# Attention and two MoE layers on one core: short chunk first, six score groups, chunk 0 left unnormalised until y

## The diff under test

The short chunk of 48 tokens a quarter becomes chunk 0, and all others follow with 128; the last chunk is a full one. The score groups start after chunk 1: six (five of 512 tokens a quarter and one of 384) in place of seven (six of 512 and one of 64), and they are made at the start of iterations 4g rather than 4g-2. Chunk 0 goes on with its exponentials unnormalised; the reciprocals of its sums are made in iteration 0, turned and broadcast by TensorE (`turn_scale`), and its y is multiplied by them at the start of iteration 1. The last two of G's four pieces are split, and the last is multiplied, inside iteration 0. In stage 1 the exponential of the last group, the weights, the mass fold and the additions of h change places. The warm-up has 14 transposes in place of 8.

```diff
+    SHORT = QTOK - (CHUNKS - 1) * SPAN
...
-    TAIL = 64
-    GROUPS2 = [(g * 4 * SPAN, WINDOW) for g in range(LAST)] + [(QTOK - TAIL, TAIL)]
+    FIRST2 = SHORT + SPAN
+    GROUPS2 = [(t, min(WINDOW, QTOK - t)) for t in range(FIRST2, QTOK, 4 * SPAN)]
+    STAGE2 = len(GROUPS2)
...
-    S2_AT = ((0, 9),) + tuple((4 * g - 2, 9) for g in range(1, GROUPS))
-    SCORES_AT = ((0, 10),) + tuple((4 * g - 2, 10) for g in range(1, GROUPS))
-    EXP_AT = ((0, 13),) + tuple((4 * g - 2, 14) for g in range(1, GROUPS))
-    NORM_AT = ((1, 2),) + tuple((4 * g - 1, 2) for g in range(1, GROUPS))
+    S2_AT = ((0, 13),) + tuple((4 * g, 9) for g in range(1, STAGE2))
+    SCORES_AT = ((0, 14),) + tuple((4 * g, 10) for g in range(1, STAGE2))
+    EXP_AT = ((1, 1),) + tuple((4 * g, 14) for g in range(1, STAGE2))
+    NORM_AT = tuple((4 * g + 1, 2) for g in range(STAGE2))
...
-    WARM_UP = 8
+    SCALE_TURN, SCALE_BANK = 11, 6
+    G_LAST, G_HI_STEP, G_SPLIT_STEP = 3, {2: 2, 3: 5}, {1: 0, 2: 3, 3: 6}
+    WARM_UP = 14
...
         def span(c):
-            return min(SPAN, QTOK - c * SPAN)
+            return SHORT if c == 0 else SPAN
+        def start(c):
+            return 0 if c == 0 else SHORT + (c - 1) * SPAN
...
             load_x(2)
+            load_x(3)
             sp.dma_start(w_in2_sb[:, :], w_in2).then_inc(w_in2_loaded, 16)
-            load_x(3)
             load_x(4)
+            load_x(5)
             sp.dma_start(w_out2_sb[:, :], w_out2).then_inc(w_out2_loaded, 16)
-            load_x(5)
...
-            turn_p1(0)
             for g in range(1, LAST):
                 for q in range(QUARTERS):
                     turn_x(g, q)
+                    if (g, q) == (1, 1):
+                        turn_p1(0)
...
             turn_p1(LAST)
-            partial_h(LAST - 1)
             pe.wait_ge(mass_steps, 2)
             nc.tensor.matmul(ps[:, STAT_BANK, MASS], fold[:, :], mass1[:, 0:1], start=True, stop=True).then_inc(mass_folded, 1)
+            partial_h(LAST - 1)
             partial_h(LAST)
...
             g_piece(0)
             g_piece(1)
+            turn_first(0)
             g_piece(2)
-            turn_first(0)
-            g_piece(3)
+            def turn_scale():
+                n = span(0)
+                pe.wait_ge(first_steps, first_done(1, 2))
+                for q in range(QUARTERS):
+                    last = nc.tensor.transpose(ps[:, SCALE_BANK, q * n:(q + 1) * n],
+                                               mass0[0:n, 0, 2, q:q + 1].broadcast_to([n, 128]), ident[0:n, 0:n])
+                last.then_inc(scale_turned, 1)
...
+                    if (i, p) == (0, G_LAST):
+                        g_piece(3)
+                    if (i, p) == (0, SCALE_TURN):
+                        turn_scale()
...
             for g in range(1, LAST):
                 exp1(g)
                 copy_x_odd(g)
+                if g == LAST - 1:
+                    exp1(LAST)
                 copy_p1(g)
-            exp1(LAST)
-            copy_x_odd(LAST)
             act.wait_ge(top_steps, 4)
             nc.scalar.activation(weights[:, :], peaks[:, :], ACT.Exp, bias=top[:, 1:2], scale=SCALE).then_inc(weights_ready, 1)
+            copy_x_odd(LAST)
...
             exp_first(0)
-            for j in range(3):
+            for j in range(2):
                 g_hi_piece(j)
             copy_first(0)
-            g_hi_piece(3)
...
-            for q in (0, 2):
-                copy_x_even(LAST, q)
+            copy_x_even(LAST, 0)
             dve.wait_ge(weights_ready, 1)
...
+            copy_x_even(LAST, 2)
...
-            for g in range(BY_ACT, 5):
-                add_h(g)
+            add_h(3)
...
-            add_h(5)
...
+            add_h(4)
+            add_h(5)
             add_h(6)
...
             shift_first(0)
-            weigh_first(0)
-            pack_first(0)
-            for j in range(PIECES):
-                g_piece(j)
+            dve.wait_ge(first_exp, 1)
+            pack_first(0, e0, 2)
+            g_piece(0)
...
+                        if i == 1:
+                            dve.wait_ge(y_ready, 1)
+                            dve.wait_ge(scale_copied, 1)
+                            nc.vector.tensor_tensor(out_sb[:, 0, 0:w], y, out_sb[:, 1, 0:w], ALU.mult).then_inc(y_scaled, 1)
+                            y = out_sb[:, 0, 0:w]
...
+                    for j in G_SPLIT_STEP:
+                        if (i, p) == (0, G_SPLIT_STEP[j]):
+                            g_piece(j)
+                    if (i, p) == (0, SCALE_TURN + 1):
+                        dve.wait_ge(scale_turned, 1)
+                        nc.vector.tensor_copy(out_sb[:, 1, 0:width(0)], ps[:, SCALE_BANK, 0:width(0)]).then_inc(scale_copied, 1)
                     if i == 0 and p == SECOND_AT:
+                        weigh_first(0, 4)
                         shift_first(1)
```

More of the change, by code:

```diff
@@ L41, in attention_moe_kernel @@
     WINDOW = 512
-    TAIL = 64
-    GROUPS2 = [(g * 4 * SPAN, WINDOW) for g in range(LAST)] + [(QTOK - TAIL, TAIL)]
-    assert (CHUNKS - 1) // 4 == LAST and 4 * SPAN <= WINDOW and (CHUNKS - 1) * SPAN >= QTOK - TAIL
+    FIRST2 = SHORT + SPAN
+    GROUPS2 = [(t, min(WINDOW, QTOK - t)) for t in range(FIRST2, QTOK, 4 * SPAN)]
+    STAGE2 = len(GROUPS2)
+    assert 4 * SPAN <= WINDOW and all(n % SQUARE == 0 for _, n in GROUPS2)
     LAG_OUT1, LAG_IN2, LAG_OUT2 = 3, 5, 8
@@ L83, in attention_moe_kernel @@
         early.close()
-        e_late = sb("e_late", [128, GROUPS - 2, WINDOW], fp32)
+        e_late = sb("e_late", [128, STAGE2 - 2, WINDOW], fp32)
         e_hi = sb("e_hi", [128, WINDOW], fp32r)
@@ L139, in attention_moe_kernel @@
         peak0 = sb("peak0", [SPAN, QUARTERS], fp32)
-        mass0 = sb("mass0", [SPAN, 3, QUARTERS], fp32)
-        peak2 = sb("peak2", [128, GROUPS, WINDOW // SQUARE], fp32)
+        mass0 = sb("mass0", [SPAN, 2, 3, QUARTERS], fp32)
+        peak2 = sb("peak2", [128, STAGE2, WINDOW // SQUARE], fp32)
         mass2 = sb("mass2", [128, 3, WINDOW // SQUARE], fp32)
@@ L175, in attention_moe_kernel @@
         first_ready, first_steps, first_exp = sem("first_ready"), sem("first_steps"), sem("first_exp")
+        scale_turned, scale_copied, y_scaled = sem("scale_turned"), sem("scale_copied"), sem("y_scaled")
         first_turned, first_stacked = sem("first_turned"), sem("first_stacked")
@@ L228, in out_parts @@
         def out_parts(c):
-            return (c * SPAN + span(c) - 1) // BLOCK - c * SPAN // BLOCK + 1
+            return (start(c) + span(c) - 1) // BLOCK - start(c) // BLOCK + 1
         def exists(chunk):
@@ L236, in since, with first_done @@
             return (i - begin[0]) * TILES + p - begin[1]
+        def first_done(c, step):
+            return 7 * c + step
         def stacks_before(c):
@@ L275, in _ @@
                     for part in range(out_parts(t)):
-                        b = t * SPAN // BLOCK + part
-                        begin, end = max(t * SPAN, b * BLOCK), min(t * SPAN + span(t), (b + 1) * BLOCK)
+                        b = start(t) // BLOCK + part
+                        begin, end = max(start(t), b * BLOCK), min(start(t) + span(t), (b + 1) * BLOCK)
                         sp.dma_start(out_chunks[b, :, :].rearrange("c (q n) -> c q n", q=QUARTERS)[:, :, begin - b * BLOCK:end - b * BLOCK],
-                                     out[:, :, begin - t * SPAN:end - t * SPAN]).then_inc(out_stored[t % 2], 16)
+                                     out[:, :, begin - start(t):end - start(t)]).then_inc(out_stored[t % 2], 16)
                 c = i + 1
                 if c >= 2 and exists(c):
-                    g = c // 4
-                    first = c * SPAN - GROUPS2[g][0]
+                    g = (c - 2) // 4
+                    first = start(c) - GROUPS2[g][0]
                     sp.wait_ge(stack_turned, 2 * (g + 1))
@@ L433, in first_scores @@
                 for q in range(QUARTERS):
-                    last = nc.tensor.matmul(ps[0:SPAN, FIRST_BANK[c], q * M:(q + 1) * M],
-                                            x_t_q[:, q, c * SPAN:(c + 1) * SPAN], h_t[:, 0:M], start=True, stop=True)
+                    last = nc.tensor.matmul(ps[0:span(c), FIRST_BANK[c], q * M:(q + 1) * M],
+                                            x_t_q[:, q, start(c):start(c) + span(c)], h_t[:, 0:M], start=True, stop=True)
                 last.then_inc(first_ready, 1)
             def turn_first(c):
-                pe.wait_ge(first_steps, 8 * (c + 1))
+                pe.wait_ge(first_steps, first_done(c, (4, 8)[c]))
                 for q in range(QUARTERS):
-                    last = nc.tensor.transpose(ps[:, TURN_BANK[c], q * SPAN:(q + 1) * SPAN],
-                                               pack[:, q, :, :].rearrange("p s m -> p (s m)"), ident[0:SPAN, 0:SPAN])
+                    last = nc.tensor.transpose(ps[:, TURN_BANK[c], q * span(c):(q + 1) * span(c)],
+                                               pack[0:span(c), q, :, :].rearrange("p s m -> p (s m)"),
```

(79 more changed lines are left out.)

## What the kernel has to compute

```python
def mab(q, kv):
    s = scale * (q @ kv.transpose(0, 2, 1))
    s = s - s.max(-1, keepdims=True)
    a = np.exp(s)
    a /= a.sum(-1, keepdims=True) + 1e-09
    return a @ kv
h = mab(I, x)                     # stage 1: 32 rows that summarise all tokens
x = mab(x, h)                     # stage 2
x = leaky(x @ w_in1) @ w_out1     # MoE 1, leaky(v) = max(0.01 v, v)
h2 = x @ w_in2
out = (h2 * sigmoid(1.702 * h2)) @ w_out2     # MoE 2
```

## The kernel as it stood

| | before |
|---|---|
| median of 3 (lowest to highest) | 954.20 us (953.92 to 955.69) |
| profiled execution: time / span | 953.78 / 951.7 us |
| granted TensorE clock, mean | 1.00 |
| PE busy | 942.2 us (99%), 4502 matmuls |
| DVE / ACT busy | 744.3 us (78%) / 680.1 us (71%) |
| chain that ended last | PE 96%, ACT 2%, DVE 1% |

### Its profile

How to read it: one execution, slowest core, us unless ns; L and a number is a source line. 1 busy time by engine, 2 the same in 40 slices (tenths; PEclk the granted TensorE clock), 3 DMA queues, 4 the chain that set the end, 5 groups by cost and what they waited for, 6 DMA issues and landing times.

```text
span 951.7 us, 12424 instructions
## 1 busy us (share of the span) xinstructions
PE 942.2 (99%) x4502; PEld 767.2 (81%) x4502; DVE 744.3 (78%) x1368; ACT 680.1 (71%) x1315; POOL 24.7 (3%) x43
## 2 busy tenths in 40 slices
PE   8999999999999999999999999999999999999998
PEld 6667788888788888878888878888878888888887
DVE  3679789777879777779778779877788877778774
ACT  4587686777687776777767777767768777768676
POOL 6400000000000000000000000000000000000000
PEclk9999999999999999999999999999999999999999
DMA  9200000000000000000000010010000000100000
GB/s 361 88 1 12 17 8 23 12 11 23 11 12 21 3 23 22 2 23 16 8 23 17 6 23 13 10 23 13 11 23 1 22 23 1 23 20 4 16 12 16
DMA packets 48060, 23.66 MB, mean 25 GB/s; under 512 B 32640, under 2 KB 47488, under 8 KB 47488
## 3 DMA queue, kind: packets, MB, share of 16 engines
q1 hardware_dynamic: 47568, 22.38, 8.4%
q10 hardware_dynamic: 432, 0.51, 0.2%
HBM read 10.60 MB, written 6.39 MB: 18 GB/s over the span
## 4 chain that ended last, share of the span: by engine, by line
PE 96%; ACT 2%; DVE 1%; DMA 0%; issue 0%; DVEq 0%; ACTq 0%
PE ps L506 10%; PE ps L526 9%; PE ps L509 9%; PE ps L507 9%; PE ps L527 9%; PE ps L530 9%; PE ps L467 9%; PE ps L465 9%; PE ps L464 9%; PE ps L484 9%; PE ps L344 1%; ACT leaky L612 1%; PE ps L428 1%; ACT relu_hi L611 1%; PE ps L354 1%; PE ps L375 1%
## 5 line engine op out<-in xcount | busy, mean ns | idle before, releaser
L632 ACT ACTIVATE gelu<-ps 128x512 f32<-128x512 f32 (+1 forms) x400 | 236.2, 591 | 241.0 <-PE ps L530 239.4
L814 DVE TENSOR_TENSOR gelu_lo<-gelu,gelu_hi 128x512 fp32r<-128x512 f32 (+1 forms) x400 | 270.6, 677 | 151.0 <-ACT gelu_hi L633 150.7
L803 DVE TENSOR_TENSOR relu_lo<-leaky,relu_hi 128x512 fp32r<-128x512 f32 (+1 forms) x400 | 271.4, 679 | 19.1 <-ACT leaky L612 6.0
L633 ACT ACTIVATE gelu_hi<-ps 128x512 fp32r<-128x512 f32 (+1 forms) x400 | 234.4, 586 | 0.0
L614 ACT ACTIVATE leaky<-ps 128x512 f32<-128x512 f32 (+1 forms) x379 | 226.8, 598 | 0.0
L801 DVE CAST relu_hi<-leaky 128x512 fp32r<-128x512 f32 (+1 forms) x379 | 155.2, 409 | 10.5 <-ACT leaky L614 10.5
L467 PE MATMUL ps<-relu_lo,w_out_hi 128*128 128x512 f32 (+1 forms) x400 | 155.2, 388 | 1.5 <-DVE relu_lo L803 1.5
L506 PE MATMUL ps<-gelu_hi,w_out_lo 128*128 128x512 f32 (+1 forms) x400 | 155.1, 388 | 0.0
L526 PE MATMUL ps<-y_hi,w_in_lo 128*128 128x512 f32 (+1 forms) x400 | 154.4, 386 | 0.5 <-ACT gelu_hi L633 0.5
L509 PE MATMUL ps<-gelu_lo,w_out_hi 128*128 128x512 f32 (+1 forms) x400 | 154.0, 385 | 0.0
L465 PE MATMUL ps<-relu_hi,w_out_hi 128*128 128x512 f32 (+1 forms) x400 | 153.9, 385 | 0.0
(11 more groups left out here) (112 smaller groups left out, 595.9 us busy)
## 6 DMA issues: line engine op xcount, KB each, us to landing
x_t<-x_transposed SPq DMA_DIRECT2D x5, 960.0 KB, 14.2
a_stack<-hi_t SPq DMA_DIRECT2D x176, 16.0 KB, 1.8
a_stack<-lo_t SPq DMA_DIRECT2D x176, 16.0 KB, 1.8
w_out_sb<-w_out SPq DMA_DIRECT2D x2, 1024.0 KB, 12.6
w_in_sb<-w_in SPq DMA_DIRECT2D x2, 1024.0 KB, 13.7
out_chunks<-out_sb SPq DMA_DIRECT2D x3, 240.0 KB, 2.7
out_chunks<-out_sb SPq DMA_DIRECT2D x3, 224.0 KB, 2.7
out_chunks<-out_sb SPq DMA_DIRECT2D x3, 208.0 KB, 2.7
```

Of the source, the lines that this page charges most:

```text
L803: nc.vector.tensor_tensor(relu_lo[:, p % DEPTH, 0:w], leaky[:, p % DEPTH, 0:w], relu_hi[:, p % DEPTH, 0:w].bitcast(fp32), ALU.subtract).th ...
L814: nc.vector.tensor_tensor(gelu_lo[:, f % DEPTH, 0:w], gelu[:, f % DEPTH, 0:w], gelu_hi[:, f % DEPTH, 0:w].bitcast(fp32), ALU.subtract).the ...
```

## Timing with the edit

The kernel now needs 0.88% more time.

The changed kernel takes 962.65 us (median of 6, 960.09 to 965.18) against 953.93 us for the kernel before: ratio 1.0088, 95% interval 1.0076 to 1.0099. It is 8.7 us slower. The profiled execution took 963.29 us, its span is 961.1 us, 9.4 us longer than before.

What follows compares the result with a forecast made beforehand. From about 96 us on TensorE was taken to set the time, so only the two ends could move: -3.0 before the first h1, -2.0 in the fill, +1.3 at the end, sum -3.7, so 950.5 us, range 947.5 to 953.0.

Steps and rivals of the forecast that it cites:

- the fill: 2 us won: From 46 to 96 us, 4.4 us are lost to ScalarE and VectorE; a 192-column chunk was to win back 2 us.
- 3.0 us less before the first h1: Start chain shortened (sums off it 1.07 us, turns and G 0.6, stage 1 and warm-up 0.7), score groups 0.6: 3.0 us less.
- 1.3 us for the end: At the end, the full last chunk lengthens last copy, activation, split, matmuls and store: 1.3 us more in all.
- The rival named for slower: VectorE paces iteration 1 and TensorE idles 5 us more, giving 957 us with the longer end; chance of slower 0.09.

## Looking back

### Why the prediction was wrong

The forecast was 950.5 us (947.5 to 953.0), 3.5 us faster; measured were 962.65 us, 8.7 us slower.

**The main cause is the transfer of chunk 2's weights, which came too late.** Sixteen transfers are issued one every 0.63 us once the first score group is done, so the last lands 11.4 us after the group (74.2 to 85.6 us). In the kernel before, iterations 0 and 1 lasted 48.6 us and this had just room, some 0.4 us (estimate, from a landing 1.8 us after its issue). With 192 columns in place of 512 in chunk 0, iteration 1 ends at about 82.2 us, but the steps of the group that release the transfer still stand in that iteration: the issues began 6.7 us earlier than before (74.2 against 81.0), the need came 10.5 us earlier (82.2 against 92.6). TensorE waited 3.4 us and then ran at the lower of its two clocks (1.2 GHz; granted 0.50 and 0.66 in the next two stretches of 2 us); the stretch from there to the end took 875.5 us, against 873.6 us without the wait, 1.9 us more. The Trainium skill, in TensorE: Matmul & The Clock Gate, section "HAM oscillation — how this bites in real kernels", tells of TensorE waiting for a DMA and starting the next tile at the lower clock. The trace agrees: a 3.4 us wait, then 0.50. With the weights taken from a source that is ready early the kernel took 956.49 us; with the first group moved three to four steps ahead and nothing left out, 956.19 us. That is 6.2 to 6.5 of the 8.7 us. In the trace of the first of these 5.3 us of it are the wait and the clock (iterations 0 and 1 took 40.4 in place of 44.0 us, the stretch behind them 873.8 in place of 875.5); the other 1.2 us are a first h1 that came earlier in that execution, which neither edit touches. The forecast never priced this transfer; its rows (start of issue, 0.63 us each, first use) stood in the trace of the kernel before and would have shown the margin.

**The step "the fill: 2 us won" failed in sign.** It reckoned that the matmul rate lost while the pipeline fills, 4.4 us between 46 and 96 us, would shrink with a narrow chunk. The work taken out of the fill does not go away, though: it stands at the end as a full last chunk. What the order of the chunks does by itself is read from two kernels in which TensorE does not wait for the transfer: all as changed but the narrow chunk last (953.88 us), and the narrow chunk first with the first group moved ahead (956.19 us). In their traces iterations 0 and 1 took 51.6 and 38.8 us, 12.8 us less with the narrow chunk first, and the stretch after chunk 2's first h1 858.6 and 873.6 us, 15.0 us more, 1.4 us of that for the longer last store and copies. So apart from the end the narrow chunk in the fill lost 0.8 us where 2 us were to be won.

**The step "3.0 us less before the first h1" was right in size and worth nothing in the end.** Of its 3.0 us, 0.6 were for the score groups and 2.4 for the start, and the first h1 came 2.4 us earlier. That the figure fits so well is partly luck: with the first group moved ahead and the same instructions in front, the first h1 stood at 40.38 in place of 41.62. But with the old chunk order and all the rest as changed, where the first h1 also came 2.5 us earlier, the kernel took 953.88 us, the time of the kernel before: iterations 0 and 1 took 51.6 us in place of 48.6. The last piece of G (1.02 us of TensorE) now lies there, and TensorE's waits (1.0 us for chunk 1's pack, 0.5 us each for y and gelu, 0.9 us others) sum to 2.9 us against 2.2 us before. That is 1.7 of the 3.0 us; where the other 1.3 us went was not traced. The matmul of G was moved behind the first h1, not removed. The saved score group shows only as 0.5 us of the rest (859.1 to 858.6), close to the 0.6 named.

**The step "1.3 us for the end" was right.** From the end of the last matmul to the end of the span it took 3.05 us before and 4.42 us after, 1.4 us more.

**The rival named for slower** (VectorE paces iteration 1, TensorE idles 5 us more, 957 us) had the right place and the wrong engine for most of it. VectorE was busy 11.1 of the 12 us from 64 to 76, but with only the transfer's wait taken away 5.3 us were gone, and moving five casts off VectorE as well shortened iterations 0 and 1 by only 0.6 us more.

The parts add up. The moved work cost 3.0 us, the wait 3.4, the lower clock behind it 1.9, the narrow chunk in the fill 0.8 and the longer end 1.4; a first fall of the clock, near 52 us, cost about 1.7 us (estimate: granted 0.95, 0.50 and 0.69 in the three stretches of 2 us from 50 to 56 us). Less the 2.4 us of the start and the 0.5 us of the score group, that is 9.3 us, where the span grew by 9.4 us.

What stays open: the four kernels without the late transfer are still 1.5 to 2.8 us slower than the kernel before, measured beside them at 953.87 and 954.37 us. Most of the spread between their executions goes with the clock: of 38 executions, the 18 with a mean granted clock of 0.999 or 1.000 took 953.99 to 956.79 us, median 955.2, the 8 with 0.996 or less 957.69 to 960.84 us (where in the others the clock fell is not on record, since one of each kernel was profiled). At the high clock only 0.8 to 1.3 us are left, no more than the 1.4 us of the longer end. Moving five casts off VectorE gave 955.85 us, too close to tell. What set off the first fall of the clock, near 52 us, was not found. A wait of TensorE of 1.2 to 1.3 us stood in front of it wherever it was seen, but one execution with such a wait had no fall.

### What to carry to other kernels

Before work is shortened or reordered at the front of a pipeline, list what has a fixed time of its own behind it (here a chain of DMA issues of 10 us), and compare its end with its first use: the margin, 0.4 us here, is what the shortening may take. Making the piece in the fill narrow moves its work to where the pipeline is full; compare both prices first (here 12.8 us saved in the fill against 15.0 us added behind it). An earlier start pays only if the work in front was removed: look whether it turns up a few microseconds later (here iterations 0 and 1 grew by 3.0 us). And when executions of one kernel differ, set their times beside their granted clocks before looking for another cause (here 955.2 us at the high clock, 957.7 us and more at 0.996 or less).

### What the runs showed of the hardware

A tiny VectorE operation on the start chain took 1.07 us in the changed kernel and 0.23 us in the kernel with the earlier group. In the first it began 0.23 us after a GpSimd subtraction and ended with it; in the second it began 0.1 us ahead of one. The timelines, first the changed kernel, then the other:
```profile
31.51 1.27 POOL L346 TENSOR_TENSOR w_out_lo<-w_out_sb,w_out_hi 128x512 fp32r<-128x512 f32 x1
...
31.74 1.07 DVE L708 TENSOR_SCALAR peak_by_q<-quarter_mask,peak_col 128x4 f32<-128x4 f32 x1
```
```profile
31.52 0.23 DVE L708 TENSOR_SCALAR peak_by_q<-quarter_mask,peak_col 128x4 f32<-128x4 f32 x1
31.62 1.27 POOL L346 TENSOR_TENSOR w_out_lo<-w_out_sb,w_out_hi 128x512 fp32r<-128x512 f32 x1
```
That is 0.84 of the 1.24 us by which the first h1 differs between these two executions, with the same instructions in front of it (41.62 and 40.38 us). The Trainium skill, SBUF — State Buffer, section "SBUF: two separate sides", calls the port pair that VectorE and GpSimd share an exclusive lock, not a bandwidth split; these rows agree.

Narrow matmuls cost more than their share: at a granted clock of 1.00, 192 columns took 0.11 us from start to start and 512 took 0.227 us (ten in 2.27 us), so 38% of the columns took half the time. Rows of the changed kernel:
```profile
77.78 0.27 PE L557 MATMUL ps<-y_hi,w_in_lo 128*128 128x192 f32 x1
77.89 0.27 PE L558 MATMUL ps<-y_hi,w_in_hi 128*128 128x192 f32 x1
...
101.14 0.39 PE L511 MATMUL ps<-a_stack,g_stack 128*128 128x512 f32 x1
103.41 0.39 PE L511 MATMUL ps<-a_stack,g_stack 128*128 128x512 f32 x1
```
